# Half of the rectified rows of each tile turned by GpSimd block copies and a VectorE 32x32 transpose

**Profile.** The page is one execution under the profiler, slowest core; times in us unless marked ns, Lnnn a source line. Parts: engine busy times, 40 slices in busy tenths (PEclk is TensorE's granted clock), DMA queues, the critical chain, the costliest instruction groups (busy, mean ns, idle before and its releaser), DMA issues.

```text
span 652.6 us, 12578 instructions
## 1 busy us (share of the span) xinstructions
PE 631.3 (97%) x4110; PEld 490.3 (75%) x4111; DVE 458.3 (70%) x713; ACT 388.9 (60%) x501; POOL 59.6 (9%) x85
## 2 busy tenths in 40 slices
PE   8899989999999999999999999899999999999996
PEld 6677757777776777776668888678878888888884
DVE  6999999998788689775778678564743563355463
ACT  2899768896678686786877472343622342262270
POOL 4100000000300001200001222001010010000101
PEclk9999998999999999999999999989999999999999
DMA  9904365200433000525000732563641371155250
GB/s 267 281 2 157 137 161 194 65 2 1 139 123 128 2 1 9 189 90 170 1 1 8 263 97 89 189 207 120 185 138 48 108 223 45 47 177 161 62 163 6
DMA packets 46248, 72.69 MB, mean 111 GB/s; under 512 B 9299, under 2 KB 19027, under 8 KB 46208
## 3 DMA queue, kind: packets, MB, share of 16 engines
q1 hardware_dynamic: 27568, 56.66, 27.4%
q10 hardware_dynamic: 15600, 6.35, 4.5%
q0 software_dynamic: 3040, 9.13, 3.7%
HBM read 60.87 MB, written 12.16 MB: 112 GB/s over the span
## 4 chain that ended last, share of the span: by engine, by line
PE 57%; DVE 19%; issue 12%; ACT 6%; DMA 2%; ACTq 2%; POOL 1%; DVEq 0%; POOLq 0%
PE PS L788 17%; PE PS L817 16%; PE PS L681 11%; PE PS L626 4%; PE PS L797 2%; DVE qq L1581 2%; DVE ww L1569 2%; DVE qq L1564 2%; ACT ww L1096 2%; PE PS L578 1%; DVE gl L1587 1%; PE PS L562 1%; DMA yg<-by_expert 1%; DVE WL L1436 1%; PE PS L662 1%
## 5 line engine op out<-in xcount | busy, mean ns | idle before, releaser
L681 PE MATMUL PS<-WH,gh 128*128 128x512 f32 x256 | 103.7, 405 | 3.2 <-DVE WL L1436 1.9
L681 PE MATMUL PS<-WH,gl 128*128 128x512 f32 x256 | 100.6, 393 | 0.0
L681 PE MATMUL PS<-WL,gh 128*128 128x512 f32 x256 | 100.5, 392 | 0.0
L1212 ACT ACTIVATE hh<-PS 128x512 fp32r<-128x512 f32 x40 | 22.0, 596 | 87.0 <-PE PS L797 47.4
L1663 DVE TENSOR_TENSOR WL<-raw,WH 128x1024 f32 (+1 forms) x48 | 55.8, 1217 | 15.3 <-ACT WH L1186 15.2
L681 PEld LDWEIGHTS PS<-WH,gh 128*128 128x128 f32 x256 | 48.5, 189 | 21.2 <-issue 8.5
L817 PE MATMUL PS<-WH,hh 128*128 (+1 forms) x160 | 63.0, 394 | 0.1
L1186 ACT ACTIVATE WH<-raw 128x1024 f32 (+1 forms) x48 | 47.6, 1054 | 25.7 <-issue 11.6
L817 PE MATMUL PS<-WH,hl 128*128 (+1 forms) x160 | 62.4, 390 | 0.0
L817 PE MATMUL PS<-WL,hh 128*128 (+1 forms) x160 | 62.3, 389 | 0.0
L681 PEld LDWEIGHTS PS<-WH,gl 128*128 128x128 f32 x256 | 48.5, 189 | 10.7
(11 more groups left out here) (282 smaller groups left out, 1210.7 us busy)
## 6 DMA issues: line engine op xcount, KB each, us to landing
raw<-in_w SPq DMA_DIRECT2D x48, 512.0 KB, 5.2
raw<-in_w_in SPq DMA_DIRECT2D x36, 512.0 KB, 5.0
zy<-by_expert ACTq DMA_DIRECT2D x76, 64.0 KB, 2.9
raw<-in_w_out SPq DMA_DIRECT2D x8, 512.0 KB, 6.4
by_expert<-junk SPq DMA_DIRECT2D x1, 2080.0 KB, 9.8
wr<-in_w_in SPq DMA_DIRECT2D x4, 512.0 KB, 9.9
x_0a<-in_x SPq DMA_DIRECT2D x8, 128.0 KB, 4.5
x_1a<-in_x SPq DMA_DIRECT2D x8, 128.0 KB, 5.7
```

What stands on the lines that cost most here:

```text
L681: mm = pe.matmul(PS[:, 2 + t, :], a[:, v % 2, e, t * P:t * P + P], w[:, 8 + p, e * 512:e * 512 + 512], start=(p == 0 and e == 0 and i == 0 ...
```

**Timings so far.**

| | before |
|---|---|
| time, median of 3 | 654.71 us |
| the profiled execution's own time | 654.47 us |
| its span | 652.6 us |
| mean granted TensorE clock | 0.991 of full speed |
| busy: TensorE / VectorE / ScalarE / GpSimd | 631.3 (97%) / 458.3 (70%) / 388.9 (60%) / 59.6 us (9%) |
| between 440 and 620 us: TensorE busy | 179.75 of 180 us |
| transposes of `hsb` (L797) | 168, 4 of them every 0.44 us |
| output transfers `out<-osb,oidx` | 21, 2.7 us from issue to landing |

**Reference program.**

```python
# B, H, S, Ns, D = 4, 8, 512, 32, 64 -> 4 * (512 + 32) = 2176 rows of 512
def _attn_ref(x, state):
    a = softmax(x @ state.T / sqrt(D));  xread = a @ state
    a2 = softmax(state @ x.T / sqrt(D)); sread = a2 @ x
    return concatenate([xread, sread], axis=2)

def _moe_ref(x, w_in, w_out):            # 512 -> 2048 -> 512
    h = x @ w_in
    return (h * tanh(softplus(h))) @ w_out

def _moe2_ref(x, expert_emb, tau, w1, w2):   # 8 experts, 512 -> 1024 -> 512
    logits = normalized(x) @ normalized(expert_emb).T / tau
    expert_idx = argmax(logits, axis=1)
    gate_w = softmax(logits)[expert_idx]
    for e in range(8):
        mask = expert_idx == e
        h = maximum(x[mask] @ w1[e], 0.0)
        out[mask] = gate_w[mask, None] * (h @ w2[e])
```

**Patch.** The first half of `hsb` (j = 0) of tiles 2 to 19 is no longer transposed by TensorE. GpSimd copies it in sixteen blocks of 32x128 between groups of 32 partitions to `zh`, and VectorE turns `zh` by one transpose of 32x32 blocks to `ht`, which `h_hi` and `h_lo` read in place of the PSUM bank. To match the resulting order of the hidden elements, the first half of `w2` is loaded with its rows in another order (each partition holds rows 4p to 4p+3), and the transposes that TensorE still does of the first half (tiles 0, 1 and 20) take every fourth column. The second half (j = 1) is transposed by TensorE as before. In flagged bodies the first four weight copies (`whi`) come behind `relu` and `y_hi`, and the first four subtractions (`wlo`) behind `y_lo`. PB waits for the two halves of the low part separately.

```diff
@@ -251,6 +251,9 @@
         zy = put("zy", [P, 4, P])
         yt = put("yt", [P, KT, P])
         gt = put("gt", [P, 2])
+        put = overlay(qq_at)
+        zh = put("zh", [P, 4, 4, 32])
+        ht = put("ht", [P, 4, P])
 
 
         def heads(j):
@@ -339,6 +342,7 @@
         e0_rdy, e1_rdy, e2_rdy = sem("e0_rdy"), sem("e1_rdy"), sem("e2_rdy")
         tb_v, tab_rdy = sem("tb_v"), sem("tab_rdy")
         in_yg, in_zy, in_gt, zy_t = sem("in_yg"), sem("in_zy"), sem("in_gt"), sem("zy_t")
+        zh_rdy, zh_t = sem("zh_rdy"), sem("zh_t")
         ty_t, yh_rdy, yl_rdy, gid_rdy = (sem(n) for n in ("ty_t", "yh_rdy", "yl_rdy", "gid_rdy"))
         p1_mm, hs_rdy, hh_rdy, hl_rdy, tr_t = (sem(n) for n in ("p1_mm", "hs_rdy", "hh_rdy", "hl_rdy", "tr_t"))
         p2_mm, o_rdy, o_out = sem("p2_mm"), sem("o_rdy"), sem("o_out")
@@ -350,7 +354,7 @@
         x_v = x.rearrange("b h (p u t) d -> b u p h (t d)", u=2, p=32)
         w_out_v = w_out.rearrange("(m j p) n -> m p j n", p=P, j=2)
         w1_v = w1.rearrange("e (p k) f -> e p k f", k=KT)
-        w2_v = w2.rearrange("e (m j p) n -> (e m) p j n", p=P, j=2)
+        w2_v = [w2[:, 0:512].rearrange("e (p m j) n -> e m p j n", p=P, j=2), w2[:, 512:1024].rearrange("e (m j p) n -> e m p j n", p=P, j=2)]
         scr_v = scratch.rearrange("(e r) c -> r e c", e=E)
 
         block = ctx.enter_context(nc.Block())
@@ -416,7 +420,7 @@
                     if b < KT:
                         sp.dma_start(raw[:, b % NSTAGE], w1_v[bass.ds(e, 1), :, b].rearrange("o p f -> (o p) f")).then_inc(in_raw[b % NSTAGE], 16)
                     else:
-                        sp.dma_start(raw_v[:, b % NSTAGE], w2_v[bass.ds(e * (BLK - KT) + (b - KT), 1)].rearrange("m p j n -> (m p) j n")).then_inc(in_raw[b % NSTAGE], 16)
+                        sp.dma_start(raw_v[:, b % NSTAGE], w2_v[(b - KT) // 2][bass.ds(e, 1), (b - KT) % 2].rearrange("o p j n -> (o p) j n")).then_inc(in_raw[b % NSTAGE], 16)
 
             sp.wait_ge(e0_rdy, 1)
             expert(sp.value_load(etab[0:1, E_FIRST:E_FIRST + 1], min_val=0, max_val=E - 1), 0)
@@ -510,15 +514,34 @@
             scatter("z")
 
             pool.wait_ge(tab_rdy, 1)
-            tiles = pool.value_load(etab[0:1, E_TILES:E_TILES + 1], min_val=NT, max_val=WT)
-            with pool.Fori(0, tiles) as t:
-                pool.wait_ge(o_rdy, t + 1)
-                pool.wait_ge(oi_rdy, t + 1)
+            less4 = pool.value_load(etab[0:1, E_LESS4:E_LESS4 + 1], min_val=NT - 4, max_val=WT - 4)
+
+            def out_rows(t):
+                pool.wait_ge(o_rdy, at(t, 1, 1))
+                pool.wait_ge(oi_rdy, at(t, 1, 1))
                 pool.sem_inc(begun, 1)
                 g.indirect_dma_start(out=out, out_offset=bass.IndirectOffsetOnAxis(ap=oidx[:, 0:1], axis=0),
                                      in_=osb[:], in_offset=None,
                                      bounds_check=out_end, oob_is_err=False).then_inc(o_out, 16)
-            pool.wait_ge(o_out, 16 * tiles)
+
+            def h_spread(t, j):
+                pool.wait_ge(hs_rdy, at(t, 2, j + 1))
+                pool.wait_ge(zh_t, at(t, 1, -2))
+                pool.wait_ge(o_out, at(t, 16, -16))
+                pool.sem_inc(begun, 1)
+                for q in range(4):
+                    for s in range(4):
+                        g.tensor_copy(zh[32 * q:32 * q + 32, s], hsb[32 * s:32 * s + 32, 512 * j + P * q:512 * j + P * q + P]
+                                      .rearrange("p (f k) -> p k f", k=4)).then_inc(zh_rdy, 1)
+
+            out_rows((0, 0))
+            with pool.Fori(0, less4 + 1) as i:
+                h_spread((i, 2), 0)
+                pool.wait_ge(zh_rdy, at((i, 2), 16, -16))
+                out_rows((i, 1))
+            out_rows((less4, 2))
+            out_rows((less4, 3))
+            pool.wait_ge(o_out, 16 * (less4 + 4))
 
         @block.tensor
         def _(pe):
@@ -794,7 +817,8 @@
                 for j in js:
                     pe.wait_ge(hs_rdy, at(t, 2, j + 1))
                     for m in range(4):
-                        mm = pe.transpose(PS[:, 3 + j, m * P:m * P + P], hsb[:, (4 * j + m) * P:(4 * j + m + 1) * P], ident[:])
+                        cols = slice(m, 512, 4) if j == 0 else slice(512 + m * P, 640 + m * P)
+                        mm = pe.transpose(PS[:, 3 + j, m * P:m * P + P], hsb[:, cols], ident[:])
                     mm.then_inc(tr_t, 1)
 
             def PB(t, ms=range(FT), end=False, at_place=None):
@@ -802,7 +826,7 @@
                 early = first(t) or second(t)
                 if first(t):
                     pe.wait_ge(y_ea, len(UNITS))
-                pe.wait_ge(hl_rdy, at(t, 2, 1 if early and ms[-1] < 4 else 2))
+                pe.wait_ge(hl_rdy, at(t, 2, 1 if ms[-1] < 4 else 2))
                 if not early and not end:
                     pe.wait_ge(o_rdy, at(t))
                 if not first(t):
@@ -965,18 +989,20 @@
             with pe.Fori(0, less4) as i:
                 t = (i, 3)
                 here = place(t)
-                TR(after(t, -1))
+                TR(after(t, -1), (1,))
                 PA(t, at_place=here)
                 prev = place(after(t, -1))
-                PB(after(t, -1), at_place=prev)
+                PB(after(t, -1), range(4), at_place=prev)
+                PB(after(t, -1), range(4, FT), at_place=prev)
             last = (less4, 3)
             here = place(last)
-            TR(after(last, -1))
+            TR(after(last, -1), (1,))
             PA(last, at_place=here)
             prev = place(after(last, -1))
             PB(after(last, -1), (0, 1), at_place=prev)
             TR(last, (0,))
             PB(after(last, -1), (2, 3), at_place=prev)
+            pe.wait_ge(hl_rdy, at(last, 2))
             TR(last, (1,))
             PB(after(last, -1), (4, 5, 6, 7), at_place=prev)
             PB(last, end=True)
@@ -1199,17 +1225,29 @@
 
             def relu(t, j):
                 act.wait_ge(p1_mm, at(t, 2, j + 1))
-                if not first(t):
-                    act.wait_ge(tr_t, at(t, 2))
+                if second(t):
+                    act.wait_ge(tr_t, 2)
+                elif not first(t):
+                    act.wait_ge(tr_t, at(t, 1, 2))
+                    act.wait_ge(zh_rdy, at(t, 16, -32))
                 a.activation(hsb[:, j * 512:j * 512 + 512], PS[:, j, :], ACT.Relu).then_inc(hs_rdy, 1)
 
             def h_hi(t, j, end=False):
-                act.wait_ge(tr_t, at(t, 2, j + 1))
+                if end:
+                    act.wait_ge(tr_t, at(t, 1, j + 3))
+                elif first(t) or second(t):
+                    act.wait_ge(tr_t, at(t, 2, j + 1))
+                elif j == 1:
+                    act.wait_ge(tr_t, at(t, 1, 3))
+                else:
+                    act.wait_ge(zh_t, at(t, 1, -1))
                 if second(t) and j == 0:
                     act.wait_ge(pb_half, 1)
                 elif not first(t) and not end:
                     act.wait_ge(p2_mm, at(t))
-                a.activation(hidden(end)[0][:, 4 * j:4 * j + 4, :], PS[:, 3 + j, :].rearrange("p (k m) -> p k m", k=4), ACT.Copy).then_inc(hh_rdy, 1)
+                by_pe = end or j == 1 or first(t) or second(t)
+                h = PS[:, 3 + j, :].rearrange("p (k m) -> p k m", k=4) if by_pe else ht[:, 4 * j:4 * j + 4, :]
+                a.activation(hidden(end)[0][:, 4 * j:4 * j + 4, :], h, ACT.Copy).then_inc(hh_rdy, 1)
 
             t0 = (0, 0)
             left, right = slice(0, 1), slice(1, 2)
@@ -1371,9 +1409,11 @@
             h_hi(t1, 0)
             h_hi(t1, 1)
             y_hi(t2)
+            act.wait_ge(tab_rdy, 2)
+            start = start_of((0, 3))
+            less4 = act.value_load(etab[0:1, E_LESS4:E_LESS4 + 1], min_val=NT - 4, max_val=WT - 4)
             act.wait_ge(tab_rdy, 3)
-            less4 = act.value_load(etab[0:1, E_LESS4:E_LESS4 + 1], min_val=NT - 4, max_val=WT - 4)
-            load_turned((0, 3), start_of((0, 3)))
+            load_turned((0, 3), start)
 
             def body(t, flag):
                 start = start_of(after(t, 2))
@@ -1381,13 +1421,12 @@
                     o = act.value_load(tab[0:1, bass.ds(at(t, 1, T_ORD), 1)], min_val=0, max_val=E - 1)
                     base = act.snap((o + 1) * BLK)
                     slot = act.value_load(tab[0:1, bass.ds(at(t, 1, T_OTHER), 1)], min_val=0, max_val=8)
-                    if not first(t):
-                        act.wait_ge(p1_mm, at(t, 2))
-                    for b in range(KT):
-                        whi(base, b, slot)
                 relu(t, 0)
                 relu(t, 1)
                 y_hi(after(t))
+                if flag:
+                    for b in range(KT):
+                        whi(base, b, slot)
                 load_turned(after(t, 2), start)
                 h_hi(t, 0)
                 h_hi(t, 1)
@@ -1681,8 +1720,15 @@
             def h_lo(t, j, end=False):
                 dve.wait_ge(hh_rdy, at(t, 2, j + 1))
```

(13 more changed lines are left out.)

**Predicted.** It took TensorE to set the loop's time: 654.7 - 7.9 - 4.6 + 2.2 - 1 + 1 = 644.4 us, the last 1 for tile 20's later rectification; with small new waits 645.5 us, 8 in 10 between 642.5 and 651.

**Effect.** Run time went up by 6.7%.

The kernel after takes 699.12 us (median of 4; 697.64 to 700.0), the kernel before 654.74 us beside it. The ratio is 1.0675, with a 95% interval of 1.0659 to 1.0692: the change costs 44 us.

The account below looks back on a forecast made before the run.

Parts of the forecast that it names:

- the saving: In the loop, four of eight TensorE transposes go in tiles 2 to 19: 18 times 0.44 us, 7.9 us, all on the path.
- the reordering: Mostly at tile 2: TensorE waits of 2.92 and 1.70 us go, a new 2.2 us wait comes, 1 us may come back.
- copies 4.8, ..., about 10.5 us in all. It fits into the new turn of 11.3 us: In the loop, copies through output landing take about 10.5 us, hidden in TensorE's new 11.3 us turn with 0.8 us spare.
- the ring: Per tile: copies 4.8, transpose 1.1, index copy and scaling 0.9, issue 0.9, landing 2.7, about 10.5 us before the next copies.
- My strongest way to slower: In the loop, copies take 0.45 us each (stride or VectorE beside them), 12.9 us per turn, kernel near 671 us; slower 0.11.
- all ways to slower together: Whole kernel: the chance that the change makes it slower, put at 0.11, against faster 0.84 and within 0.3% 0.05.
- some small new waits at flagged tiles: At tiles with weight loads, small new waits take the forecast from 644.4 to 645.5 us.
- 4.6 us of waits that go: At tile 2, TensorE's waits of 2.92 us for rectified rows and 1.70 us for the low part both go.
- 2.2 us that come: At tile 2, the turned half comes behind the subtractions: a new wait of 2.2 us ahead of the second products.
- 1 us of clock: Four matmuls after tile 2's old waits took 2.07 us, against 0.91 us steady; 1 us of that may come back.

**Why the prediction was wrong.**

I predicted 645.5 us (642.5 to 651), and 699.1 us was measured.

**What is bound before: right; the saving: too large.** I said that TensorE sets the time in the loop and that four transposes less save 0.44 us in each of 18 tiles, 7.9 us. TensorE issues 72 instructions fewer. With the sixteen copies cut to four, which leaves out the move between partition groups, plain tiles run 11.4 us apart in place of 11.77 us. But that kernel takes 650.6 us, only 2.1 us under the reordering alone: TensorE is busy for 6.6 us less and idle for 4.5 us more, in waits at the tiles with weight loads.

**The step that failed first: "copies 4.8, ..., about 10.5 us in all. It fits into the new turn of 11.3 us".** That was the ring of waits from the copies of a tile over transpose, scaling and output transfer to the next copies. It was right in its members and wrong in one size. Sixteen copies take 7.25 us, for a copy comes every 0.45 us and not every 0.30 us; the rest came about as put, 5.3 us for the forecast 5.6 us. So the ring is 12.52 us, longer than the old turn of 11.77 us, and the saving is never seen. I took the price from a copy of 32x128 without a stride of four elements. With the stride moved from these copies to the transpose a copy takes 0.288 us in place of 0.398 us, and the kernel falls from 699.1 to 671.5 us. My strongest way to slower had this cause and this size (0.45 us), but I gave all ways to slower together only 0.11. It priced only the ring of plain tiles, at about 671 us, so the larger part was not in it either.

**The step that cost most: "some small new waits at flagged tiles", for which I put 1.1 us.** At the tiles at which weights are loaded a turn takes 17.9 us and the next one 14.0 us, against 12.5 us for a plain one. Eight such turns make 34.7 us over the old turn, the nine others 7.6 us. Two things meet.
- Contention. While VectorE subtracts weights, a GpSimd copy takes 1.29 us in place of 0.40 us, and the sixteen take 11.3 us. The transpose waits for them in every tile. With the subtractions in the loop cut to 8 columns the kernel takes 678.0 us, 21.1 us less, and its groups of copies are 23.5 us shorter in sum.
- The order on ScalarE. The late half is split late, four weight copies of 3.9 us in all follow it, and only then comes the rectification that the next copies need. With the short subtractions, putting that rectification first takes off another 8.7 us (669.4 us). What remains over the old kernel, 14.7 us, is about 18 times the 0.75 us by which the ring exceeds the old turn.

These shares depend on the order in which they are taken out: moving the stride alone shortens the copies in both kinds of tile and gives 27.6 us. With real subtractions, the stride gone, the scaling ahead of the transpose and the rectification early, the kernel took 657.9 us, still 0.4% slower than before.

**The reordering: right in direction, too large, and by another way.** I counted 4.6 us of waits that go, 2.2 us that come and 1 us of clock. Alone it gives 2.0 us (652.7 us, ratio 0.9976). The two waits of 4.6 us are replaced by four of 4.4 us in sum at the same tile and the next, so nothing is gained there. In the profiled executions TensorE is idle for 1.1 us more and busy for 1.8 us less, at a granted clock of 0.995 against 0.991: the gain is in the busy time. In the changed kernel the reordering is worth 5.3 us, as with the old order it takes 704.5 us.

**The clock, which I counted as a gain, became a loss.** Of the 44.6 us by which the span grew, 35.1 us is idle TensorE and 9.5 us is longer busy time. With 72 transposes of 0.11 us removed, 8 us, the remaining work takes about 17.5 us longer. After each of its three waits of 4.9 us TensorE's clock was granted at 0.50 to 0.58 for the next 3 us, about the 1.2 GHz level, and after two of three waits of 2.4 to 2.6 us it was granted at 0.51 and 0.52 for 3 us, about 2 us after work began again. A matmul of the second product rose from a mean of 394 to 434 ns in the group that meets these waits first. No run parts the clock from the waits that bring it about.

**The main cause:** the sixteen strided GpSimd copies per tile (7.25 us, and 11.3 us beside the weight subtractions) stand in a ring of waits that is longer than TensorE's turn. In plain tiles it goes on over the transpose, the scaling and the output transfer, at tiles with weight loads over the transpose, the split and four weight copies on ScalarE. With four copies in their place, which leave out the move between partition groups, the kernel took 650.6 us and not 699.1 us.

Left open: whether the output transfer's wait, 2.9 us of each plain turn, could be had more cheaply, and how much of the loss the lower clock makes by itself.

**What to carry to other kernels.**

Work taken from a full engine is paid for by latency in the engines that take it up: write down the ring of waits per tile, with the pitch of the new instruction in its own access pattern, and do it for the longest kind of tile and not only for the common one. Before GpSimd gets work in a loop, look for VectorE instructions there that read two SBUF tiles, and ask also who waits until its source is free: copies whose result nobody reads cost 19 us here. The cheap parts of a change can be worth keeping when the main part is not: the reordering with half a rectification moved forward takes 651.9 us, 0.4% under the old kernel.

**What the runs showed of the hardware.**

- A GpSimd copy of 32x128 float32 took 0.288 us with a contiguous source and 0.398 us with a stride of 16 bytes; one of 128x128 with that stride took 0.403 us, so 32 or 128 partitions made no difference. A new copy came every 0.45 us with the stride.
- Beside VectorE subtractions of two SBUF tiles (128x1024) a copy took 1.29 to 1.37 us, about one copy per subtraction, and the subtraction was slowed as well, four of them from 4.63 to 5.28 us.
- The 32x32 transpose of 128x512 on VectorE took 0.71 us from a contiguous source and 1.08 us from one with a stride of four elements.
- Transfers of 64 KB that landed in 2.2 us in the median took up to 8.9 us in a kernel in which some are issued behind four weight loads of 512 KB.
